# TensorE's part of the attention as a loop over the four batches

## The chip, the cores and the metric

The kernel runs on one core of one Trainium2 chip. The metric is the device time of one execution in microseconds, as the median of repeated runs. In the profile, PE is TensorE, DVE is VectorE, ACT is ScalarE, and SP is the engine that issues the DMAs.

## The reference

Three parts follow one another, all in float32: an attention in chunks, a soft mixture of experts over its output, and a last layer of two matrices.

```python
def attention(q, k, v, mem_k, mem_v):          # (4, 8, 768, 64); mem: 8 rows per head
    chunk, left_ctx, right_ctx = (32, 16, 8)
    scale = 1.0 / np.sqrt(D)
    for c in range(S // chunk):
        q_c = q[:, :, c_start:c_end]
        k_full = np.concatenate([mem_k, k_ctx], axis=2)      # 8 + up to 56 rows
        v_full = np.concatenate([mem_v, v_ctx], axis=2)
        scores = scale * np.matmul(q_c, k_full.transpose(0, 1, 3, 2))
        a = np.exp(scores - np.max(scores, axis=-1, keepdims=True))
        a = a / (np.sum(a, axis=-1, keepdims=True) + 1e-09)
        out[:, :, c_start:c_end] = np.matmul(a, v_full)

def moe(x, phi, w1, w2):                       # x (3072, 512), 8 experts, 4 slots each, F = 1024
    logits = x @ phi
    d = softmax(logits, 0); c = softmax(logits, 1)
    slot_input = (d.T @ x).reshape(E, S_per_e, D)
    for e in range(E):
        slot_out[e] = np.maximum(slot_input[e] @ w1[e], 0.0) @ w2[e]
    return c @ slot_out

def moe2(x, w_in, w_out, s, b):                # w_in (512, 2048), w_out (2048, 512)
    r = np.maximum(x @ w_in, 0.0)
    return (s * (r * r) + b) @ w_out
```

## The kernel before

The attention goes in 16 units of two heads each (four units make a batch). For each unit TensorE computes the scores, transposes the probabilities, multiplies them with the values, transposes the result x, and adds to the router's logits; VectorE and ScalarE do the softmax, the normalising and the copies between these steps. TensorE's program interleaves the steps of neighbouring units, and the router's work for a batch lies between the units of the next batch; all of this is written out for the 16 units, with no loop. The loads of q and k (three buffers), of v (three buffers) and of the experts' first weights stand in one queue, and each waits for its buffer to come free. Behind the attention come the experts (whose second weights are loaded once the attention has left its buffers), and then the last layer over six blocks of tokens, of which four run in a loop on TensorE.

Of the kernel before, what the change touches and what calls it, by code (L numbers as in the profile page):

```python
# [5 lines left out]
P = 128  # L6
# [6 lines left out]
CHUNK, LEFT, RIGHT = 32, 16, 8  # L13
# [4 lines left out]
def build(nc, qk, v, phi, w1, w2, w_in, w_out, s_in, b_in, out):  # L18
    UNITS = qk.shape[0]
    B, HP = 4, UNITS // 4  # L20
    D = P // 2
# [29 lines left out]
    XB = 6  # L51
    NQ, NV = 3, 3
    assert FK == HP and B == EXP // 2 and WIN == 64 and 2 * D == P and SLOTS * 4 == P and NF == 2 and NT == 6
# [58 lines left out]
    x_at = a[0]  # L112
    slot_in = sb("slot_in", [P, FEAT], base=[x_at + HP * NT * P * 4])
    x = sb("x", [P, XB, NT, P], base=a)
# [39 lines left out]

    def blocks(b):

        first = b * HP % XB
        head = min(HP, XB - first)
        return [(first, 0, head)] + ([(0, head, HP - head)] if head < HP else [])

    ctx = ExitStack()
    with ctx:
# [51 lines left out]
        def _(sp):  # L214
# [21 lines left out]
            load_values(1)  # L236
            load_qk(2)
            sp.dma_start(s_col[:], s_in.unsqueeze(0).to_broadcast([P, 1])).then_inc(const_loaded, 16)
            sp.dma_start(b_col[:], b_in.unsqueeze(0).to_broadcast([P, 1])).then_inc(const_loaded, 16)
            load_values(2)  # L240
            for n in range(UNITS):
# [178 lines left out]
        def _(dve):  # L420
# [10 lines left out]
            def normalise(n, a):  # L431

                ov = bank[OB[a]][:, 0:NT * VC].rearrange("p (t c) -> p t c", c=VC)
                dve.wait_ge(attn_made, 2 * n + 2)
                nc.vector.tensor_scalar(osum[:, a].unsqueeze(2), ov[:, :, D:VC], EPS, None, ALU.add
                                        ).then_inc(osum_ready, 1)
                dve.wait_ge(osum_ready, 4 * n + 2 * a + 1)
                nc.vector.reciprocal(orec[:, a], osum[:, a]).then_inc(osum_ready, 1)
                dve.wait_ge(osum_ready, 4 * n + 2 * a + 2)
                nc.vector.tensor_tensor(x[:, n % XB, :, a * D:(a + 1) * D], ov[:, :, 0:D],  # L440
                                        orec[:, a].unsqueeze(2).to_broadcast([P, NT, D]), ALU.mult
                                        ).then_inc(x_ready, 1)
# [23 lines left out]
            def router_den(b):  # L466

                dve.wait_ge(logit_taken, 3 * b + 3)
                nc.vector.scalar_tensor_tensor(out=den[0:ROWS], in0=den[0:ROWS], scalar=rescale[0:ROWS],
                                               in1=den_part[0:ROWS], op0=ALU.mult, op1=ALU.add  # L470
                                               ).then_inc(den_ready, 1)
# [34 lines left out]
            nc.vector.memset(den[:], 0.0).then_inc(stats_set, 1)  # L506
            nc.vector.memset(slot_sum[:], 0.0).then_inc(stats_set, 1)
            softmax(0, 0)
            softmax(0, 1)
# [147 lines left out]
        def _(pe):  # L657
            def scores(n):

                pe.wait_ge(qk_loaded[n % NQ], 16 * (n // NQ + 1))  # L660
                if n >= 1:
                    pe.wait_ge(shifted, 2 * n)
                for c in range(NCH):
                    g, t = c % G, c // G
                    for a in range(2):
                        last = nc.tensor.matmul(bank[SB[a]][g * CHUNK:(g + 1) * CHUNK, t * WIN:(t + 1) * WIN],  # L666
                                                query(n, a, c * CHUNK, CHUNK), keys(n, a, c), start=True, stop=True)
                last.then_inc(scores_made, 2)

            def prob_transposes(n, h):  # L670
                if h == 0:
                    pe.wait_ge(probs_ready, 2 * n + 2)
                if n >= 2:
                    pe.wait_ge(xt_ready, 2 * (n - 2) + h + 1)
                for t in range(HALF):
                    last = nc.tensor.transpose(bank[TB[h]][:, t * P:(t + 1) * P], prob[:, HALF * h + t], ident[:])  # L676
                last.then_inc(probT_made, 1)

            def values(n, h):

                if h == 0:
                    pe.wait_ge(v_loaded[n % NV], 16 * (n // NV + 1))
                    if n >= 1:
                        pe.wait_ge(x_ready, 2 * n)
                pe.wait_ge(probT_ready, 2 * n + h + 1)
                for c in range(HALF * h * G, HALF * (h + 1) * G):
                    g, t = c % G, c // G
                    for a in range(2):
                        last = nc.tensor.matmul(bank[OB[a]][g * CHUNK:(g + 1) * CHUNK, t * VC:(t + 1) * VC],  # L689
                                                probT[a * WIN:(a + 1) * WIN, t, g * CHUNK:(g + 1) * CHUNK],  # L690
                                                win(n, a, c), start=True, stop=True)
                last.then_inc(attn_made, 1)

            def x_transposes(n, h):

                if h == 0:
                    pe.wait_ge(x_ready, 2 * n + 2)
                if n + 1 < UNITS:
                    pe.wait_ge(probT_ready, 2 * (n + 1) + h + 1)
                for t in range(HALF):  # L700
                    last = nc.tensor.transpose(bank[TB[h]][:, t * P:(t + 1) * P], x[:, n % XB, HALF * h + t], ident[:])  # L701
                last.then_inc(xt_made, 1)

            def router_logits(n):

                b, u = n // HP, n % HP
                if n == 0:
                    pe.wait_ge(phi_loaded, 16)
                if u == 0 and b > 0:
                    pe.wait_ge(logit_taken, 3 * b)  # L710
                pe.wait_ge(xt_ready, 2 * n + 2)
                for g in range(GROUPS):
                    last = nc.tensor.matmul(bank[LB][g * SLOTS:(g + 1) * SLOTS, 0:GTOK], phi1[:, u],  # L713
                                            xT[:, g * GTOK:(g + 1) * GTOK], start=(u == 0), stop=(u == HP - 1))
                if u == HP - 1:
                    last.then_inc(logit_made, 1)

            def router_tokens(b):

                pe.wait_ge(logit_taken, 3 * b + 3)  # L720
                if b > 0:
                    pe.wait_ge(comb_lo, 2 * b)
                for i, part in enumerate((disp_e, raw_t)):
# [4 lines left out]

            def router_slots(b):

                pe.wait_ge(tok_ready, 4 * b + 4)
                for first, to, count in blocks(b):
                    for j in range(2):
                        for g in range(GROUPS):
                            last = nc.tensor.matmul(bank[RB][g * SLOTS:(g + 1) * SLOTS, to * P:(to + count) * P],  # L735
                                                    disp[:, j, g], x[:, first:first + count, 2 * g + j],
                                                    start=(j == 0), stop=(j == 1))
                last.then_inc(slot_made, 1)

            def router_combine(b, h):  # L740
# [4 lines left out]
                else:  # L745
                    pe.wait_ge(comb_lo, 2 * b + 1)
                for t in range(HALF):
# [3 lines left out]
                last.then_inc(combT_made, 1)  # L751

            scores(0)
            pe.wait_ge(ident_ready, 4 + NF + GROUPS)
            for n in range(UNITS + 1):
                b, u = n // HP - 1, n % HP
                if n < UNITS:
                    prob_transposes(n, 0)
                    prob_transposes(n, 1)
                if n + 1 < UNITS:  # L760
                    scores(n + 1)
                if n >= 1:
                    x_transposes(n - 1, 0)
                    x_transposes(n - 1, 1)
                if b >= 0 and u == 1:
                    router_tokens(b)
                if b >= 0 and u == 2:
                    router_combine(b, 0)
                if b >= 0 and u == 3:
                    router_combine(b, 1)  # L770
                if n < UNITS:
                    values(n, 0)
                    values(n, 1)
                if n >= 1:
                    router_logits(n - 1)
                if b >= 0 and u == 1:
                    router_slots(b)

# [7 lines left out]
                                ).then_inc(stat_made, 1)  # L786
            router_slots(B - 1)
            pe.wait_ge(merge_ready, 7)
# [111 lines left out]
            pe.wait_ge(wh_lo, 2)  # L900
            pe.wait_ge(comb_lo, 2 * B)
            hidden(0, 0, 0)
# [67 lines left out]
```

## Time and profile before

| | before |
|---|---|
| median of three runs | 525.56 us (525.5 to 527.38) |
| the profiled execution's own time | 521.99 us |
| its span in the trace | 519.8 us |
| TensorE busy, matmul instructions | 441.8 us (85%), 5057 |
| VectorE busy | 262.0 us (50%) |
| ScalarE busy | 188.9 us (36%) |
| 0 to 43 us: granted clock, DMA share | 0.94, 0.71 |
| 43 to 97 us: granted clock, DMA share | 0.85, 0.79 |
| 97 to 151 us: granted clock, DMA share | 0.79, 0.87 |
| 151 to 218 us: granted clock, DMA share | 0.90, 0.84 |
| 218 to 519.8 us: granted clock, DMA share | 0.98, 0.06 |

The span is what the trace covers of the profiled execution. The first three stretches are the attention (its last values matmul starts at 150.9 us), the fourth is the end of the router and the experts, and the last is the last layer. The DMA share is the mean busy share of the 16 DMA engines. In the chain of waits, "issue" is time in which an engine waited for nothing that the profile shows.

### The profile page before, as it was taken

The numbers are of one execution on the slowest core, as the hardware profiler recorded it, in microseconds if no ns is written. First come the engines' busy times: TensorE is split into PE (matmuls) and PEld (weight loads), VectorE is DVE, ScalarE is ACT, GpSimd is POOL, SyncE is SP. The second block draws the span as 40 slices with busy tenths as digits, with TensorE's granted clock in tenths as the row PEclk, the third lists the DMA queues.
The fourth block names the chain that finished last, engine by engine and source line by source line (L and its number), as shares of the span: only waits on it lengthen the run. The fifth ranks groups of instructions, "written<-read, shape, count | busy, mean of one in ns | idle before, by whom it ended". The sixth has DMA issues, their size and how long they took to land.

```text
span 519.8 us, 11828 instructions
## 1 busy us (share of the span) xinstructions
PE 441.8 (85%) x5057; PEld 326.7 (63%) x5057; DVE 262.0 (50%) x481; ACT 188.9 (36%) x350; POOL 24.3 (5%) x29
## 2 busy tenths in 40 slices
PE   3556857767767988469999999999999999999997
PEld 2444645545443233147878888888888888888885
DVE  2543745646534110499666444645645464446453
ACT  2332433235221110564554344344344343443440
POOL 2000000000000000591000000000000000000000
PEclk9997887888775999988999999999999999999999
DMA  8766968769975699800002000200200020002002
GB/s 331 275 259 214 387 249 327 290 241 398 420 293 221 267 430 420 339 0 1 1 2 81 0 1 0 81 0 0 81 0 0 0 81 0 0 0 82 0 2 81
DMA packets 13530, 76.07 MB, mean 146 GB/s; under 512 B 2224, under 2 KB 2224, under 8 KB 9392
## 3 DMA queue, kind: packets, MB, share of 16 engines
q1 hardware_dynamic: 13488, 75.44, 36.8%
q8 instruction: 35, 0.57, 0.4%
q14 instruction: 7, 0.06, 0.0%
HBM read 69.14 MB, written 6.29 MB: 145 GB/s over the span
## 4 chain that ended last, share of the span: by engine, by line
PE 81%; issue 8%; DVE 6%; ACT 3%; DMA 1%; DVEq 0%; ACTq 0%
PE bank L875 17%; PE bank L876 17%; PE bank L877 16%; PE bank L666 4%; PE bank L866 4%; PE bank L676 4%; PE bank L805 3%; PE bank L689 3%; PE bank L829 3%; PE bank L713 2%; PE bank L735 2%; PE bank L701 2%; DVE sqr L614 1%; DVE wo_lo L623 1%; DVE g_lo L618 1%
## 5 line engine op out<-in xcount | busy, mean ns | idle before, releaser
L875 PE MATMUL bank<-wo_hi,g_hi 128*128 128x512 f32 x384 | 152.5, 397 | 8.0 <-DVE g_lo L618 4.6
L876 PE MATMUL bank<-wo_lo,g_hi 128*128 128x512 f32 x384 | 151.7, 395 | 0.0
L877 PE MATMUL bank<-wo_hi,g_lo 128*128 128x512 f32 x384 | 150.7, 392 | 0.0
L614 DVE TENSOR_TENSOR sqr<-relu 128x512 f32<-128x512 f32 x96 | 69.6, 725 | 111.6 <-ACT relu L400 111.6
L400 ACT ACTIVATE relu<-bank 128x512 f32<-128x512 f32 x96 | 57.4, 598 | 160.7 <-PE bank L866 156.4
L875 PEld LDWEIGHTS bank<-wo_hi,g_hi 128*128 128x128 f32 x384 | 72.9, 190 | 26.1 <-issue 9.8
L876 PEld LDWEIGHTS bank<-wo_lo,g_hi 128*128 128x128 f32 x384 | 73.0, 190 | 16.1 <-issue 0.2
L877 PEld LDWEIGHTS bank<-wo_hi,g_lo 128*128 128x128 f32 x384 | 72.8, 190 | 16.1
L618 DVE TENSOR_TENSOR g_lo<-sqr,g_hi 128x512 fp32r<-128x512 f32 x96 | 69.3, 722 | 3.9
L403 ACT ACTIVATE g_hi<-relu 128x512 fp32r<-128x512 f32 x96 | 60.8, 634 | 3.1
L689 PE MATMUL bank<-v_win,probT 64*32 64x65 f32 x1536 | 22.8, 240 | 31.9 <-issue 31.9
L866 PE MATMUL bank<-comb,wh 128*128 (+1 forms) x96 | 38.4, 402 | 3.0 <-DVE wh L596 2.5
L689 PEld LDWEIGHTS bank<-v_win,probT 64*32 64x32 f32 x1536 | 18.1, 112 | 36.2 <-issue 35.9
L312 ACT ACTIVATE probT<-bank 128x384 f32<-128x384 f32 x32 | 15.0, 490 | 58.8 <-PE bank L676 57.6
L425 DVE TENSOR_REDUCE smax<-bank 128x6 f32<-128x384 f32 x32 | 17.7, 552 | 33.3 <-PE bank L666 33.3
L666 PE MATMUL bank<-qkT 64*32 64x64 f32 x1536 | 22.8, 261 | 9.2 <-DMA qkT<-in_qk 5.4
L319 ACT ACTIVATE prob<-prob 128x384 f32<-128x384 f32 x32 | 16.6, 522 | 32.7 <-DVE prob L427 32.7
L666 PEld LDWEIGHTS bank<-qkT 64*32 64x32 f32 x1536 | 19.2, 123 | 13.4 <-issue 7.9
L676 PE MATMUL bank<-ident,prob 128*128 128x128 f32 x96 | 19.5, 356 | 9.1 <-ACT prob L319 5.5
L676 PEld LDWEIGHTS bank<-ident,prob 128*128 128x128 f32 x96 | 14.3, 181 | 19.5 <-issue 16.2
L866 PEld LDWEIGHTS bank<-comb,wh 128*128 128x128 f32 x96 | 18.1, 189 | 8.0 <-DVE wh L596 3.4
L630 DVE SCALAR_TENSOR_TENSOR y_out<-bank,s_col,bias 128x512 f32<-128x512 f32 x24 | 16.7, 750 | 12.2 <-PE bank L877 12.2
(99 smaller groups left out, 304.5 us busy)
## 6 DMA issues: line engine op xcount, KB each, us to landing
ring<-in_w SPq DMA_DIRECT2D x16, 1024.0 KB, 9.9
qkT<-in_qk SPq DMA_DIRECT2D x16, 876.0 KB, 7.8
v_win<-in_v SPq DMA_DIRECT2D x16, 780.0 KB, 5.8
ring<-in_w SPq DMA_DIRECT2D x5, 2048.0 KB, 13.5
w_first<-in_w SPq DMA_DIRECT2D x3, 2048.0 KB, 12.1
out<-y_out SPq DMA_DIRECT2D x24, 256.0 KB, 2.1
ring<-in_w_in SPq DMA_DIRECT2D x4, 1024.0 KB, 21.6
ring<-in_w_out SPq DMA_DIRECT2D x4, 1024.0 KB, 16.6
```

Of the source, the lines that this page charges most:

```text
L400: nc.scalar.activation(relu[:, f % 2], bank[4 + f % 2][:], ACT.Relu).then_inc(relu_ready, 1)
L403: nc.scalar.activation(g_hi[:, f % 4], relu[:, f % 2], ACT.Square).then_inc(hi_ready, 1)
L425: nc.vector.tensor_reduce(smax[:, a], sv, X, ALU.max).then_inc(max_ready, 1)
L614: nc.vector.tensor_tensor(sqr[:, f % 2], relu[:, f % 2], relu[:, f % 2], ALU.mult).then_inc(sqr_ready, 1)
L618: nc.vector.tensor_tensor(g_lo[:, f % 4], sqr[:, f % 2], g_hi[:, f % 4].bitcast(F32), ALU.subtract).then_inc(lo_ready, 1)
L666: last = nc.tensor.matmul(bank[SB[a]][g * CHUNK:(g + 1) * CHUNK, t * WIN:(t + 1) * WIN], query(n, a, c * CHUNK, CHUNK), keys(n, a, c), sta ...
L676: last = nc.tensor.transpose(bank[TB[h]][:, t * P:(t + 1) * P], prob[:, HALF * h + t], ident[:])
L689: last = nc.tensor.matmul(bank[OB[a]][g * CHUNK:(g + 1) * CHUNK, t * VC:(t + 1) * VC], probT[a * WIN:(a + 1) * WIN, t, g * CHUNK:(g + 1) * ...
L866: nc.tensor.matmul(bank[4 + f % 2][:], wh[:, f * P:(f + 1) * P], comb[:, bass.ds(blk * BLK, BLK)], start=True, stop=True).then_inc(h_made, 1)
L875: nc.tensor.matmul(bank[t][:], g_hi[:, f % 4, cols], wo_hi[:, f], start=(f == 0), stop=False)
L876: nc.tensor.matmul(bank[t][:], g_hi[:, f % 4, cols], wo_lo[:, f], start=False, stop=False)
L877: last = nc.tensor.matmul(bank[t][:], g_lo[:, f % 4, cols], wo_hi[:, f], start=False, stop=(f == KF - 1))
```

## The change

TensorE's program for the attention becomes a loop of four turns, one for each batch, with four units in the body, and the loop's first instruction is placed on a block boundary of the instruction fetch (`head_slot`). A body that is the same in each turn needs its buffers at fixed places, so the q and k buffers go from three to four, the v buffers from three to two, and the six blocks of x are handed out by a new rule (`block_of`), with two variants of the code that reads them, chosen by the batch's parity. What is different in the first or last turn stands under `pe.If`. Waits in the loop are on values computed from the loop's counter, and three semaphores start with an advance (the added memsets), so that these values are positive. The programs of VectorE, ScalarE and the loads stay written out.

```diff
@@ sizes, places @@
-    NQ, NV = 3, 3
+    NQ, NV = 4, 2
-    slot_in = sb("slot_in", [P, FEAT], base=[x_at + HP * NT * P * 4])
+    slot_in = sb("slot_in", [P, FEAT], base=[x_at])
-    def blocks(b):
-
-        first = b * HP % XB
-        head = min(HP, XB - first)
-        return [(first, 0, head)] + ([(0, head, HP - head)] if head < HP else [])
+    def block_of(n):
+
+        b, u = n // HP, n % HP
+        return 2 * (b % 2) + u if u < 2 else 2 + u
@@ loads (SP) @@
             load_values(1)
             load_qk(2)
+            load_qk(3)
             sp.dma_start(s_col[:], s_in.unsqueeze(0).to_broadcast([P, 1])).then_inc(const_loaded, 16)
             sp.dma_start(b_col[:], b_in.unsqueeze(0).to_broadcast([P, 1])).then_inc(const_loaded, 16)
-            load_values(2)
@@ VectorE @@
-                nc.vector.tensor_tensor(x[:, n % XB, :, a * D:(a + 1) * D], ov[:, :, 0:D],
+                nc.vector.tensor_tensor(x[:, block_of(n), :, a * D:(a + 1) * D], ov[:, :, 0:D],
-                dve.wait_ge(logit_taken, 3 * b + 3)
+                dve.wait_ge(logit_taken, 3 * b + 6)
+            nc.vector.memset(osum[:, 1], 0.0).then_inc(xt_ready, 4)
+            nc.vector.memset(orec[:, 0], 0.0).then_inc(logit_taken, 3)
+            nc.vector.memset(orec[:, 1], 0.0).then_inc(comb_lo, 2)
@@ TensorE @@
-            def scores(n):
-
-                pe.wait_ge(qk_loaded[n % NQ], 16 * (n // NQ + 1))
-                if n >= 1:
-                    pe.wait_ge(shifted, 2 * n)
+            def scores(u):
+
                 for c in range(NCH):
                     g, t = c % G, c // G
                     for a in range(2):
                         last = nc.tensor.matmul(bank[SB[a]][g * CHUNK:(g + 1) * CHUNK, t * WIN:(t + 1) * WIN],
-                                                query(n, a, c * CHUNK, CHUNK), keys(n, a, c), start=True, stop=True)
+                                                query(u, a, c * CHUNK, CHUNK), keys(u, a, c), start=True, stop=True)
                 last.then_inc(scores_made, 2)
 
             def prob_transposes(n, h):
-                if h == 0:
-                    pe.wait_ge(probs_ready, 2 * n + 2)
-                if n >= 2:
-                    pe.wait_ge(xt_ready, 2 * (n - 2) + h + 1)
+
+                pe.wait_ge(probs_ready, 2 * n + 2)
+                pe.wait_ge(xt_ready, 2 * n + (h + 1))
                 for t in range(HALF):
                     last = nc.tensor.transpose(bank[TB[h]][:, t * P:(t + 1) * P], prob[:, HALF * h + t], ident[:])
                 last.then_inc(probT_made, 1)
 
-            def values(n, h):
-
-                if h == 0:
-                    pe.wait_ge(v_loaded[n % NV], 16 * (n // NV + 1))
-                    if n >= 1:
-                        pe.wait_ge(x_ready, 2 * n)
-                pe.wait_ge(probT_ready, 2 * n + h + 1)
+            def values(u, h):
+
                 for c in range(HALF * h * G, HALF * (h + 1) * G):
                     g, t = c % G, c // G
                     for a in range(2):
                         last = nc.tensor.matmul(bank[OB[a]][g * CHUNK:(g + 1) * CHUNK, t * VC:(t + 1) * VC],
                                                 probT[a * WIN:(a + 1) * WIN, t, g * CHUNK:(g + 1) * CHUNK],
-                                                win(n, a, c), start=True, stop=True)
+                                                win(u, a, c), start=True, stop=True)
                 last.then_inc(attn_made, 1)
 
-            def x_transposes(n, h):
-
-                if h == 0:
-                    pe.wait_ge(x_ready, 2 * n + 2)
-                if n + 1 < UNITS:
-                    pe.wait_ge(probT_ready, 2 * (n + 1) + h + 1)
-                for t in range(HALF):
-                    last = nc.tensor.transpose(bank[TB[h]][:, t * P:(t + 1) * P], x[:, n % XB, HALF * h + t], ident[:])
-                last.then_inc(xt_made, 1)
-
-            def router_logits(n):
-
-                b, u = n // HP, n % HP
-                if n == 0:
-                    pe.wait_ge(phi_loaded, 16)
-                if u == 0 and b > 0:
-                    pe.wait_ge(logit_taken, 3 * b)
-                pe.wait_ge(xt_ready, 2 * n + 2)
+            def x_transposes(n, at, next_values):
+
+                pe.wait_ge(x_ready, 2 * n + 2)
+                for h in range(2):
+                    if next_values is not None:
+                        pe.wait_ge(probT_ready, 2 * n + (h + 3))
+                    if next_values is not None and h == 1:
+                        pe.wait_ge(*next_values)
+                    for t in range(HALF):
+                        last = nc.tensor.transpose(bank[TB[h]][:, t * P:(t + 1) * P], x[:, at, HALF * h + t], ident[:])
+                    last.then_inc(xt_made, 1)
+
+            def router_logits(n, b, u):
+
+                if u == 0:
+                    pe.wait_ge(logit_taken, 3 * b + 3)
+                pe.wait_ge(xt_ready, 2 * n + 6)
                 for g in range(GROUPS):
                     last = nc.tensor.matmul(bank[LB][g * SLOTS:(g + 1) * SLOTS, 0:GTOK], phi1[:, u],
                                             xT[:, g * GTOK:(g + 1) * GTOK], start=(u == 0), stop=(u == HP - 1))
@@ -717,23 +709,22 @@
 
             def router_tokens(b):
 
-                pe.wait_ge(logit_taken, 3 * b + 3)
-                if b > 0:
-                    pe.wait_ge(comb_lo, 2 * b)
+                pe.wait_ge(logit_taken, 3 * b + 6)
+                pe.wait_ge(comb_lo, 2 * b + 2)
                 for i, part in enumerate((disp_e, raw_t)):
                     for j in range(2):
                         last = nc.tensor.transpose(bank[RB][:, (2 * i + j) * ROWS:(2 * i + j + 1) * ROWS],
                                                    part[0:ROWS, j * P:(j + 1) * P], ident[0:ROWS, 0:ROWS])
                 last.then_inc(tok_made, 1)
 
-            def router_slots(b):
+            def router_slots(b, even):
 
                 pe.wait_ge(tok_ready, 4 * b + 4)
-                for first, to, count in blocks(b):
+                for first, half in ((even, 0), (4, 1)):
                     for j in range(2):
                         for g in range(GROUPS):
-                            last = nc.tensor.matmul(bank[RB][g * SLOTS:(g + 1) * SLOTS, to * P:(to + count) * P],
-                                                    disp[:, j, g], x[:, first:first + count, 2 * g + j],
+                            last = nc.tensor.matmul(bank[RB][g * SLOTS:(g + 1) * SLOTS, half * 2 * P:(half + 1) * 2 * P],
+                                                    disp[:, j, g], x[:, first:first + 2, 2 * g + j],
                                                     start=(j == 0), stop=(j == 1))
                 last.then_inc(slot_made, 1)
 
@@ -743,38 +734,67 @@
                     pe.wait_ge(comb_ready, 4 * b + 4)
                     pe.wait_ge(slot_added, b + 1)
                 else:
-                    pe.wait_ge(comb_lo, 2 * b + 1)
+                    pe.wait_ge(comb_lo, 2 * b + 3)
                 for t in range(HALF):
                     tile = HALF * h + t
                     four = comb4[:, tile % 2, tile // 2].rearrange("p r s -> p (r s)")
                     last = nc.tensor.transpose(bank[RB][:, t * P:(t + 1) * P], four, ident[:])
                 last.then_inc(combT_made, 1)
 
+            pe.wait_ge(ident_ready, 4 + NF + GROUPS)
+            pe.wait_ge(phi_loaded, 16)
+            pe.wait_ge(qk_loaded[0], 16)
             scores(0)
-            pe.wait_ge(ident_ready, 4 + NF + GROUPS)
-            for n in range(UNITS + 1):
-                b, u = n // HP - 1, n % HP
-                if n < UNITS:
+            with nc.Fori(0, B, engines=[pe.engine], head_slot={pe.engine: 0}) as b:
+                for u in range(HP):
+                    n = b * HP + u
                     prob_transposes(n, 0)
-                    prob_transposes(n, 1)
-                if n + 1 < UNITS:
-                    scores(n + 1)
-                if n >= 1:
-                    x_transposes(n - 1, 0)
-                    x_transposes(n - 1, 1)
-                if b >= 0 and u == 1:
-                    router_tokens(b)
-                if b >= 0 and u == 2:
-                    router_combine(b, 0)
-                if b >= 0 and u == 3:
-                    router_combine(b, 1)
-                if n < UNITS:
-                    values(n, 0)
-                    values(n, 1)
-                if n >= 1:
-                    router_logits(n - 1)
-                if b >= 0 and u == 1:
-                    router_slots(b)
+                    if u < HP - 1:
+                        pe.wait_ge(qk_loaded[u + 1], 16 * b + 16)
+                        prob_transposes(n, 1)
+                        scores(u + 1)
+                    else:
+                        with pe.If(b < B - 1):
+                            pe.wait_ge(qk_loaded[0], 16 * b + 32)
+                        prob_transposes(n, 1)
+                        with pe.If(b < B - 1):
+                            scores(0)
+
+                    loaded = (v_loaded[u % NV], 16 * (n // NV) + 16)
+                    if u == 0:
+                        with pe.If(b == 0):
+                            pe.wait_ge(probT_ready, 2)
+                            pe.wait_ge(v_loaded[0], 16)
+                        with pe.If(b > 0):
+                            x_transposes(n - 1, 5, loaded)
+                    elif u < 3:
+                        with pe.If(b % 2 == 0):
+                            x_transposes(n - 1, u - 1, loaded)
+                        with pe.If(b % 2 == 1):
+                            x_transposes(n - 1, u + 1, loaded)
+                    else:
+                        x_transposes(n - 1, 4, loaded)
+                    if u > 0:
+                        with pe.If(b > 0):
+                            if u == 1:
+                                router_tokens(b - 1)
+                            else:
+                                router_combine(b - 1, u - 2)
+                    values(u, 0)
+                    values(u, 1)
+                    if u == 0:
+                        with pe.If(b > 0):
+                            router_logits(n - 1, b - 1, HP - 1)
+                    else:
+                        router_logits(n - 1, b, u - 1)
+                    if u == 1:
+                        with pe.If(b % 2 == 1):
+                            router_slots(b - 1, 0)
+                        with pe.If(b > 0):
+                            with pe.If(b % 2 == 0):
+                                router_slots(b - 1, 2)
+            x_transposes(UNITS - 1, 5, None)
+            router_logits(UNITS - 1, B - 1, HP - 1)
...
-            router_slots(B - 1)
+            router_slots(B - 1, 2 * ((B - 1) % 2))
...
-            pe.wait_ge(comb_lo, 2 * B)
+            pe.wait_ge(comb_lo, 2 * B + 2)
```

## Rows read from the trace of the kernel before

**Rows 1.** PE's waits, 0 to 152 us: idle in total, times, longest
```profile
PE bank L689 <- issue: 31.9, 10, 4.6
...
PE bank L666 <- issue: 3.8, 3, 1.5
PE bank L676 <- issue: 3.6, 2, 2.7
```

**Rows 2.** Timeline of PE, 17 to 26 us: start, duration, line, instructions [idle before]
```profile
19.65 0.71 PE L666 MATMUL bank<-qkT 64*32 64x64 f32 x47 [1.55 <-issue]
20.29 0.87 PE L701 MATMUL bank<-ident,x 128*128 128x128 f32 x6
21.10 0.99 PE L689 MATMUL bank<-v_win,probT 64*32 64x65 f32 x74
24.14 0.42 PE L689 MATMUL bank<-v_win,probT 64*32 64x65 f32 x22 [2.06 <-issue]
```

**Rows 3.** The page's part on DMA queues: packets, MB, share of 16 engines
```profile
q8 instruction: 35, 0.57, 0.4%
```

## The prediction

> [...]
## The result and the profile after

With the change the kernel takes 517.38 us (median of 4 runs, 516.22 to 517.77) against 525.53 us before (median of 4, 524.23 to 527.38). The ratio is 0.9842 with a 95% interval of 0.9807 to 0.9878: 1.6% or 8.2 us faster. The profiled executions differ by less, 521.99 us before and 517.06 us after, with spans of 519.8 and 514.9 us, so the traces have to explain 4.9 us; the rest of the 8.2 us is spread of the runs that the traces cannot show. The profiled execution before was itself faster than each of the four timed ones.

The attention ended (last values matmul) at 151.00 us before and at 145.89 us after, 5.1 us earlier, and what follows it kept its length: the whole difference of the traces lies in the attention. The idle time of TensorE in it, 0 to 155 us, after, by what ended it (in total, times, longest):

```profile
PE bank L682 <- issue: 20.4, 8, 5.2
PE bank L674 <- issue: 12.4, 2, 6.6
PE bank L665 <- DMA phi<-in_phi: 10.1, 1, 10.1
...
PE bank L696 <- issue: 1.8, 7, 0.3
```

Against [rows 1] the sum of the issue waits hardly moved: 39.3 us before, 35.2 us with the 0.6 us of the scores after. But they lie elsewhere. The page's instruction queue fell from 35 packets [rows 3] to:

```profile
q8 instruction: 26, 0.43, 0.3%
```

Each of these packets is a block of TensorE's code: 16 KB in both kernels (0.57 MB over 35, 0.43 MB over 26), and 256 instructions. Before, each of the 15 waits of [rows 1] ends 1.2 to 1.6 us after a packet of q8 has landed, and from one of them to the next the trace has exactly 256 or 512 instruction records of TensorE: 126 or 127 matmuls, or 253 or 254, with as many weight loads (one more or less where a step ends between the two), and for the rest its waits on semaphores. Packets that came in time left no wait: the one at 30.4 us had landed at 31.3, and the matmuls ran on without an issue wait until the next late block.

The windows view, cut where each turn begins (first transpose of its first unit), tells the rest. Its columns are the stretch, its length, busy time and instructions of PE, of its weight loads, of DVE, ACT and POOL, then the granted clock, the DMA share and GB/s. "Back edge" is the step from the end of one turn to the head of the next, and turns are counted from 0. Before, cut at the same units:

```profile
0.00:10.66 10.66, 1.62 (x96) 1.41 (x97) 2.71 (x7) 2.22 (x3) 2.81 (x14) 1.00 0.83 317
10.66:41.46 30.80, 19.22 (x828) 14.64 (x828) 14.38 (x37) 9.73 (x22) 0.00 (x0) 0.94 0.66 256
41.46:78.90 37.44, 25.55 (x866) 18.07 (x863) 20.03 (x54) 12.73 (x31) 0.00 (x0) 0.86 0.78 296
78.90:116.96 38.06, 26.87 (x878) 19.31 (x875) 20.44 (x54) 12.51 (x31) 0.00 (x0) 0.81 0.79 291
116.96:151.00 34.04, 25.30 (x763) 17.44 (x760) 17.36 (x47) 11.90 (x29) 0.00 (x0) 0.76 0.94 384
```

After, with the time between the second and the third turn as a stretch of its own:

```profile
0.00:17.42 17.42, 1.61 (x97) 1.40 (x97) 2.76 (x10) 2.22 (x3) 2.81 (x14) 1.00 0.80 313
17.42:54.94 37.52, 25.27 (x828) 18.55 (x829) 14.58 (x37) 10.04 (x22) 0.00 (x0) 0.84 0.44 158
54.94:79.07 24.13, 21.89 (x877) 16.34 (x874) 18.76 (x50) 12.49 (x31) 0.00 (x0) 0.97 1.00 404
79.07:85.70 6.63, 0.01 (x2) 0.01 (x1) 2.29 (x7) 0.11 (x1) 0.00 (x0) 0.86 1.01 411
85.70:121.97 36.27, 27.04 (x875) 18.86 (x875) 19.26 (x50) 12.61 (x31) 0.00 (x0) 0.83 0.73 266
121.97:145.89 23.92, 20.39 (x778) 15.61 (x778) 17.35 (x47) 11.64 (x29) 0.00 (x0) 0.94 0.92 359
```

Turns 1 and 3 take 24.1 and 23.9 us where the same units took 37.4 and 34.0; turn 2 takes 36.3 us behind a back edge of 6.6 us; turn 0 starts 6.8 us later and is 6.7 us longer. Three lines of PE's timeline show where the loop is entered and where it goes back for the first time (start, duration, line, instructions, idle before):

```profile
10.07 1.61 PE L665 MATMUL bank<-qkT 64*32 64x64 f32 x96 [10.07 <-DMA phi<-in_phi]
17.42 1.54 PE L674 MATMUL bank<-ident,prob 128*128 128x128 f32 x6 [5.74 <-issue]
...
54.94 1.54 PE L674 MATMUL bank<-ident,prob 128*128 128x128 f32 x6
```

Before, the same transposes came at 10.66 us and waited for the softmax alone:

```profile
10.66 1.51 PE L676 MATMUL bank<-ident,prob 128*128 128x128 f32 x6 [3.64 <-ACT prob L319]
```

The DMA view of the same stretches explains the turns. Turns 1 and 3 have no packet of the instruction queue q8 at all (a second instruction queue, q14, moved 7 packets in either kernel); the back edge at 79.07 to 85.70 us and turn 2 have these:

```profile
q8 instruction: 2, 0.03, 2.7%
...
q8 instruction: 7, 0.11, 1.2%
```

So the code stayed on the chip for turns 1 and 3, and was fetched again, block by block, for turn 2. The timeline of PE in turn 2 shows three late blocks where turn 0 had them too, and the head's:

```profile
85.70 1.54 PE L674 MATMUL bank<-ident,prob 128*128 128x128 f32 x6 [6.62 <-issue]
...
100.09 0.81 PE L682 MATMUL bank<-v_win,probT 64*32 64x65 f32 x55 [2.96 <-issue]
...
110.53 1.14 PE L682 MATMUL bank<-v_win,probT 64*32 64x65 f32 x76 [2.08 <-issue]
...
120.56 0.65 PE L682 MATMUL bank<-v_win,probT 64*32 64x65 f32 x40 [3.27 <-issue]
```

The last line places the loop's end: behind that block boundary the body has 40 values matmuls and 6 of the router's logits, with as many weight loads 92 instructions, before its branch back. The body reaches just under a hundred instructions into its eighth block.

### The profile page after: what moved, and what is told of

Read it like the earlier page. It is cut to its first block, busy times and chain, and to the rows that moved or that the text cites. A ratio compares the mean times of both kernels' runs of the same rounds, so it can differ in the third digit from the quotient of the medians.

```text
span 514.9 us, 12052 instructions
## 1 busy us (share of the span) xinstructions
PE 439.3 (85%) x5093; PEld 327.2 (64%) x5093; DVE 262.4 (51%) x484; ACT 188.8 (37%) x350; POOL 24.3 (5%) x29
## 4 chain that ended last, share of the span: by engine, by line
PE 79%; DVE 8%; issue 7%; ACT 3%; DMA 2%; SPq 0%; DVEq 0%; ACTq 0%
PE bank L895 17%; PE bank L896 17%; PE bank L897 17%; PE bank L886 4%; PE bank L665 3%; PE bank L825 3%; PE bank L682 3%; PE bank L674 3%; PE bank L849 3%; PE bank L696 2%; PE bank L726 2%; PE bank L705 2%; DMA phi<-in_phi 2%; DVE sqr L616 1%; DVE wo_lo L625 1%
## 5 line engine op out<-in xcount | busy, mean ns | idle before, releaser
L682 PE MATMUL bank<-v_win,probT 64*32 64x65 f32 x1536 | 22.7, 242 | 20.4 <-issue 20.4
L682 PEld LDWEIGHTS bank<-v_win,probT 64*32 64x32 f32 x1536 | 18.4, 113 | 24.6 <-issue 24.1
L665 PE MATMUL bank<-qkT 64*32 64x64 f32 x1536 | 22.1, 258 | 10.8 <-DMA phi<-in_phi 10.1
```

## The experiments

The theory: the gain is that of the turns whose blocks are still on the chip, eight blocks is all that stays, and the block behind the loop, fetched ahead at the end of turn 1, pushes out the first, after which turn 2 has to fetch all of them (theory A below; A1 and A2 differ in when the block behind is asked for). Rivals: the gain comes from the buffers and the order of the loads (B); or every second turn fetches for a reason of its own, such as the parity branches that it takes (C). Where an expectation names instruction 27, 123 or 139 of the eighth block, it counts the built program; the boundaries seen in the traces lie up to some 30 instructions later in the program, so the body that runs is that much shorter, and these places are about 30 too high.

### The body on nine blocks

```diff
-            with nc.Fori(0, B, engines=[pe.engine], head_slot={pe.engine: 0}) as b:
+            with nc.Fori(0, B, engines=[pe.engine], head_slot={pe.engine: 200}) as b:
```

> The loop's head stands at slot 200 of its block in place of slot 0, so that the body of 1,915 instructions lies on nine blocks instead of eight; nothing else changes. Theory A (the gain is residency: turns in which the eight blocks are still there take 24 us, turns in which they are fetched take 37 us and a back edge of up to 6.6 us): no turn keeps its blocks, some 9 blocks more are fetched in each of turns 1 and 3, and those two turns grow by 13 us each with two late back edges of about 5 us: about 550 us, clearly slower than before. Rival B (the gain comes from the other parts: four q and k buffers, the order of the waits): 517 us as with the change, however the blocks lie.

Measured: 566.26 us in one run, with 525.66 us for the kernel before beside it. The page and the windows by turn:

```profile
q8 instruction: 44, 0.72, 0.5%
```

```profile
15.40:56.24 40.84, 23.45 (x828) 16.71 (x829) 15.48 (x40) 9.93 (x22) 0.00 (x0) 0.89 0.48 168
56.24:102.86 46.62, 29.14 (x875) 20.23 (x875) 20.33 (x53) 12.49 (x31) 0.00 (x0) 0.72 0.67 246
102.86:150.47 47.61, 29.29 (x875) 20.27 (x875) 20.39 (x53) 12.71 (x31) 0.00 (x0) 0.75 0.62 229
...
```

Behind the head the next late block lies 26 matmuls on in each turn, 54 instruction records in the trace, where 256 - 200 leaves 56. The same instructions, buffers and waits, only placed elsewhere, and the kernel is 49 us slower than with the change. Each of the four turns fetches (9, 9, 9 and 8 packets, the last up to its last values matmul). Rival B falls as the main cause. The run also shows what this loop costs when nothing stays: 40.6 us more than the code written out. Theory A had expected about 550 us, 16 us too little.

### The body on eight blocks, its end a little further in

```diff
-            with nc.Fori(0, B, engines=[pe.engine], head_slot={pe.engine: 0}) as b:
+            with nc.Fori(0, B, engines=[pe.engine], head_slot={pe.engine: 16}) as b:
```

> The loop's head stands at slot 16 of its block in place of slot 0; nothing else changes. The body still lies on eight blocks, but ends at instruction 139 of the eighth in place of 123, past its middle. Theory A1 (a block is asked for at the middle of the one before it): the block behind the body is asked for before the back edge in every turn and pushes out the first, so that no turn keeps its blocks: 550 to 565 us, 40 or more packets in the instruction queue. Theory A2 (only the number of blocks under the body counts, eight fit and nine don't): the same pattern as in the change, 26 packets, 515 to 519 us.

Measured: 546.43 us in one run, with 526.25 us for the kernel before. The page:

```profile
q8 instruction: 43, 0.70, 0.6%
```

The turns had 8, 9, 9 and 7 packets, the last up to its last values matmul. PE's timeline at the end of turn 0:

```profile
48.87 0.97 PE L682 MATMUL bank<-v_win,probT 64*32 64x65 f32 x48 [2.57 <-issue]
...
54.49 1.54 PE L674 MATMUL bank<-ident,prob 128*128 128x128 f32 x6 [3.65 <-issue]
```

Theory A2 falls: this body still lies on eight blocks and yet no turn keeps its code. Behind the last boundary stand 48 values matmuls and 6 of the router (108 instructions, 92 in the change). Two packets lie in 49 to 50.84 us, before turn 0 has ended, where the change has one in the last 4.9 us of its turn 0; they fit the block behind and then the pushed-out head, and every back edge waits (3.65, 4.12 and 4.35 us). The 16 instructions between the two kernels decide. But 108 is not the middle of a block of 256, so "the middle" of theory A1 isn't shown, only that the request comes somewhere near there; and A1 had expected 550 us or more.

### 192 instructions fewer

```diff
-                    for a in range(2):
+                    for a in range(1 if u >= 2 else 2):
                         last = nc.tensor.matmul(bank[OB[a]][g * CHUNK:(g + 1) * CHUNK, t * VC:(t + 1) * VC],
```

> The values matmuls of units 2 and 3 of each turn leave out the second head (192 instructions fewer in the body, 1,723, so that it ends in the seventh block). Theory A (in the change, the block behind the body is fetched at the end of turn 1 and pushes out the first, after which turn 2 fetches all eight again; seven blocks leave a place free): turns 1, 2 and 3 all run without a fetch in 24 us or less; turn 2's 12 us and the back edge of 6.6 us go, and 192 instructions less are worth about 1 us a turn: 494 to 498 us. Rival C (every second turn fetches again whatever the size, for instance because of the parity branches that it takes): 512 to 514 us, and turn 2 still fetches.

Measured: 492.48 us in one run, 16 packets in the instruction queue q8, none of them between 47.98 us, where turn 1 begins, and 118 us. The turns took 30.1, 23.4, 23.9 and 22.7 us. Rival C falls: turn 2 takes its parity branches as before and fetches nothing.

### 96 instructions fewer

```diff
-                    for a in range(2):
+                    for a in range(1 if u >= 3 else 2):
                         last = nc.tensor.matmul(bank[OB[a]][g * CHUNK:(g + 1) * CHUNK, t * VC:(t + 1) * VC],
```

> The values matmuls of unit 3 alone leave out the second head: 96 instructions fewer, 1,819 in the body, which still ends in the eighth block, at instruction 27 of it in place of 123. Theory A1 (the block behind is asked for when the middle of the last block is near, as the change's 123 is): it is not asked for, turn 2 keeps its blocks: 495 to 499 us. Theory A2 (it is asked for as soon as the eighth block is entered): turn 2 fetches all again as in the change, 514 to 516 us.

Measured: 494.65 us in one run. The windows by turn:

```profile
17.83:50.95 33.12, 23.16 (x780) 17.15 (x781) 14.60 (x38) 9.95 (x22) 0.00 (x0) 0.74 0.52 178
50.95:74.33 23.38, 20.87 (x829) 15.47 (x827) 18.66 (x49) 12.34 (x31) 0.00 (x0) 1.00 1.00 408
74.33:98.27 23.94, 21.25 (x830) 15.46 (x827) 20.06 (x53) 12.49 (x32) 0.00 (x0) 1.00 1.01 421
98.27:121.70 23.43, 19.02 (x679) 14.38 (x676) 18.14 (x49) 11.42 (x29) 0.00 (x0) 0.96 1.02 421
```

All three later turns take 23.4 to 23.9 us, and none waits for a block. Up to the end of turn 0 there are 7 packets (one before it, six in it), then one at the very start of turn 1, taken to be the block behind the body, and no other until the attention ends (none from 51.5 to 121.7 us). So this body ends at the end of its seventh block, not 27 instructions into the eighth, and this run doesn't tell A1 from A2; it gives the size. Behind the loop the first transposes ran at 125.3 us, before the next packet (126.7 us) and with no wait by issue, so eight blocks did stay, the seven of the body and the one behind. The step from 96 to 192 instructions fewer was worth 2.2 us (494.65 to 492.48, one run each); if the first 96 are worth about as much, such a kernel with all its matmuls would take an estimated 497 us. The fetching of turn 2 with its back edge thus costs about 20 us of the change's 517.4, near the 19.0 us by which 6.6 + 36.3 exceed 23.9.

### The first scores earlier

```diff
-            pe.wait_ge(ident_ready, 4 + NF + GROUPS)
-            pe.wait_ge(phi_loaded, 16)
             pe.wait_ge(qk_loaded[0], 16)
             scores(0)
+            pe.wait_ge(ident_ready, 4 + NF + GROUPS)
...
                             pe.wait_ge(v_loaded[0], 16)
+                            pe.wait_ge(phi_loaded, 16)
```

> The first scores wait for q and k alone, as in the kernel before; the wait for phi moves into the first turn's branch. In the change the first scores started at 10.07 us (5.40 before), and the first turn began at 17.42 us (10.66 before), 5.74 us of that behind the late first block of the loop. Expected: scores at 5.4 us, the fetch of the head hidden behind the first softmax, turn 0 from about 11 us, and the whole about 6.5 us shorter than the change: 511 us. If the head's block comes late for other reasons than the position of the jump, the gap stays and the time is 513 to 517 us.

Measured: 516.68 us (median of 4), ratio to before 0.9803 with an interval of 0.9737 to 0.9869, which covers that of the change. PE's timeline:

```profile
5.58 1.62 PE L665 MATMUL bank<-qkT 64*32 64x64 f32 x96 [5.58 <-DMA qkT<-in_qk]
13.56 1.53 PE L674 MATMUL bank<-ident,prob 128*128 128x128 f32 x6 [6.36 <-issue]
...
21.59 1.51 PE L682 MATMUL bank<-v_win,probT 64*32 64x65 f32 x82 [4.21 <-issue]
```

A miss: 511 us was expected, with 513 to 517 us if the gap stays. The scores do start 4.5 us earlier, but the loop's first block came late all the same (6.36 us), the next one later than in the change (4.21 us against 1.74), and turn 0 took 39.1 us. Of the 3.9 us won at its start, 2.3 were left at its end (52.65 against 54.94 us), and no gain of the whole can be told from the spread of 514.49 to 518.31 us. The late start is a cost that the trace shows, but not one that this edit gives back.

### The buffers alone

```diff
-    NQ, NV = 3, 3
+    NQ, NV = 4, 2
...
             load_qk(2)
+            load_qk(3)
...
-            load_values(2)
```

> The kernel before with the change's buffers alone: four for q and k, two for v, loaded in the order of the change; TensorE's program stays written out, with no loop. Theory A (all of the gain is the resident turns): 524 to 527 us, as before. Rival B (the longer lead of the q and k loads gives part of the 8 us): 518 to 522 us. If the missing third buffer for v costs something: 528 us or more.

Measured, in the kernel with its code written out: 522.65 us (median of 10) against 526.25 us (median of 13), ratio 0.9938 with an interval of 0.9904 to 0.9972. That is 3.3 us of 525.5, between what the two expected. The instruction queue has its 35 packets again, and the profiled execution doesn't show where the time goes: its span is 519.7 us against 519.8, its issue waits 41.7 us against 39.3. So the buffers may have a part in the 8.2 us, with a cause that stays open; what they are worth inside the loop was not measured.

## Why the prediction was right

The main cause of the measured gain: the loop's body of just under eight blocks of 256 instructions stayed on the chip for two of its four turns. Those two turns took 24.1 and 23.9 us with no packet in the instruction queue q8, where the same units took 37.4 and 34.0 us before, 23.4 us less in all. With the loop's head moved by 200 instructions, so that no turn kept its code, the same kernel took 566.3 us. Most of the 23.4 us was paid back: 13.5 us before and in the first turn, and 4.8 us in turn 2 with the wait in front of it.

The prediction was 512 us in a range of 500 to 534, faster with a chance of 0.62; 517.38 us came. Its points, one by one:

That the issue gaps are late blocks of 256 instructions, and that a resident body is not fetched again, held. In the kernel before all 15 issue waits lie 256 or 512 instruction records apart, each behind a packet of q8 that had landed 1.2 to 1.6 us earlier. It moved 35 packets, the change 26, and the two free turns moved none. Nor did the three repeated turns of the last layer's loop: before, q8 has no packet from 300 to 470 us, and they ran from 321.9 to 464.9 us.

That eight blocks would stay for all three later turns was the author's assumption, which no row of the kernel before shows, and it was the step that failed. Turn 2 fetched all of its blocks again, behind a back edge of 6.6 us, and took 36.3 us. With 96 of each turn's instructions left out, so that the body ends by its seventh block, turns 1, 2 and 3 all ran in 23.4 to 23.9 us and the kernel took 494.7 us. With the head only 16 instructions further on, still on eight blocks, no turn kept its code and it took 546.4 us. The prediction named this danger (fetching ahead behind the last block evicts the first) as its way to the other side, but as all or nothing and at 538 us; what came was in between, and the kernels in which no turn kept its code were 8 and 28 us above that price. The two packets at the back edge before turn 2, one of them the first block, fit an eviction by the block behind. Why this happens at the end of turn 1 and not at the end of turn 0 wasn't tested: in turn 0 the eighth block had itself just come late. Nor is it settled where in a block the next one is asked for.

The cap of 18 us by DMA was too low as a bound. It took the bytes of 43 to 151 us at a full share. In the kernel with 96 instructions fewer the later turns ran at a DMA share of 1.00 to 1.02 and 408 to 421 GB/s, and they took 71 us (50.95 to 121.70) where the same units took 109.5 us before. The bytes were not the same: about 29.5 MB in those 71 us (by the GB/s of each stretch) against about 35 MB in the 109.5; more of them came behind the attention, where the share stayed at 0.98 from 121.7 to 189 us. In the change itself the later turns with the back edge took 91.0 us against 109.5, which is 18.6 us less. That this is the size forecast is luck: in turn 2 TensorE waited for its code at a DMA share of 0.73, so it was not the cap that set it.

The price of branches and waits on registers was put at 5 us in all, some of it hidden. No row of the kernel before and no run shows these 5 us, which were the author's estimate. The trace shows 1.8 us that can be taken for it: seven idle times of 0.19 to 0.35 us by issue, before the transposes of x in the units that have a branch there. The cost that came instead was at the start and was left out of the sum. The first scores now wait for phi and start at 10.07 us (5.40 before), 4.7 us later. The loop's first block then comes late: the first transposes wait 5.74 us by issue, of which 3.64 us would be the wait for the softmax that the kernel before had too, so this block costs 2.1 us, and turn 0 begins at 17.42 us in place of 10.66. With the head 16 or 200 instructions further on that block was not late, and turn 0 began at 15.4 us. Turn 0 itself grew from 30.8 to 37.5 us: the same 828 matmuls were busy 25.3 us at a granted clock of 0.84 against 19.2 us at 0.94. Why the clock was lower in it stays open. With the wait for phi moved behind the first scores, turn 0 began 3.9 us earlier, yet the kernel took 516.7 us, the same within the spread, as the next block came later.

The sum by the two traces: +6.8 us at the start, +6.7 in turn 0, -6.7 in turn 1 with the back edge behind it (24.1 + 6.6 against 37.4), -1.8 in turn 2, -10.1 in turn 3: -5.1 us, of a span that is 4.9 us shorter. So the way to the forecast is part mechanism and part luck. The mechanism, code that stays, was right; the saving of 18 us for three turns came out at 18.6 us, but from two free turns less a back edge; and 13.5 us came at the start where 5 us of branches were counted. By the traces alone the gain is 4.9 us against the 13 forecast. And in the kernel with its code written out the new buffers alone gave 3.3 us (ratio 0.9938, 0.9904 to 0.9972), without any loop, which the prediction had put at nothing; how much of the measured 8.2 us is theirs was not separated.

How much stays, by the runs: a body of seven blocks and the block behind it were kept together through all later turns (no packet of q8 from 51.5 to 121.7 us), a body on eight was kept for two turns in one kernel (24.1 and 23.9 us) and for none in another (43 packets, 546.4 us), and one on nine never (44 packets, 566.3 us). A branch back did not by itself bring a fetch: the first back edge of the change, at 54.94 us, went back across eight blocks with no packet and no gap.

## What to carry to other kernels

Where the idle time of TensorE is "issue" at steps of 256 instructions (here 126 or 127 matmuls with their weight loads and waits), count the instruction queue's packets in each stretch: that says at once whether a loop is resident. The loop here paid only in the turns for which its whole body stayed, and it stayed throughout only where it ended by its seventh block (492.5 and 494.7 us). So make the body end early: the same body cost 20 us more than the code written out when its head stood 16 instructions further on, and 41 us more at 200. And count what entering the loop costs: here turn 0 began 6.8 us later, 4.7 us of it for a wait moved ahead of the first scores and 2.1 us for the loop's late first block.

## What the runs showed of the hardware

A resident turn gains twice. Turns 1 and 2 of the change run the same matmuls (877 and 875 in the trace), in 21.9 us busy at a granted clock of 0.97 where nothing was fetched, and in 27.0 us at 0.83 where the engine stood idle between blocks. So 5.1 of the 12.1 us between these turns are matmuls that ran longer, and 7.0 us are idle time.

The waits for a block vary much. In the change, turn 0 has five gaps of over 1 us for its eight blocks: 5.74 us at the head, then 1.74, 2.73, 5.19 and 2.10 us. Turn 2 has four, 6.62 us at the back edge and 2.96, 2.08 and 3.27 us inside. The other blocks held TensorE up by less than 1 us.
